# Hashed attention and two MLPs on one core: V-product layout, row-sum guard, prologue order and first MLP tile

### What is the reference?

```python
q_bits = einsum('bhsd,dk->bhsk', q, proj) > 0        # 6 bits a token; the same for k
mask = bucket(q_bits)[..., :, None] == bucket(k_bits)[..., None, :]
scores = where(mask, (q @ k.T) / sqrt(64), -1e9)
attn = exp(scores - scores.max(-1))
attn = attn / (attn.sum(-1) + 1e-9)
x = (attn @ v) laid out as (1536, 512)
h = x @ w_in1;  x = (h * tanh(softplus(h))) @ w_out1
h = x @ w_in2;  x = ((a0 + a1*h + a2*h^2 + a3*h^3) /
                     (1 + |b0|*|h| + |b1|*h^2 + 1e-6)) @ w_out2
```

### Which lines change?

- `pt_hi` and `pt_lo` are laid out by key tile and then by query tile, so that the moving operand of a V product is one run of 384 elements where it was three of 128. The writers (ScalarE, VectorE, GpSimd) now write three runs of 128 where they wrote one of 384.
- The 1e-9 guard of the row sums moves from VectorE (one operation a head) to ScalarE (one a pair).
- Prologue: the projection comes from the host already placed, in one transfer in place of four; its split is four operations in place of eight, and it stands ahead of the q and k splits. `k_lo` of pair 0 is formed by VectorE in place of GpSimd. The spread transfers of head (0,0) are issued part by part as their source is ready, then V, then its code, and only then q and k of pair 1, the spreads of head (0,1) and the coefficients. The bit products take q of both halves first, then k.
- At the end of the attention, VectorE does the first step of the MLP ahead of the last pair's first normalisation; `out_high` and `out_low` of that pair follow later on ScalarE and GpSimd.

```diff
-        pt_hi = sb("pt_hi", [P, 2, OT, 2, HALF], F32R, att)
-        pt_lo = sb("pt_lo", [P, 2, OT, 2, HALF], F32R, att)
+        pt_hi = sb("pt_hi", [P, 2, QT, OT, P], F32R, att)
+        pt_lo = sb("pt_lo", [P, 2, QT, OT, P], F32R, att)
...
+        def of_tile(parts, t, o):
+            return parts[:, t // OT, OT * o:OT * o + OT, t % OT, :]
+        def by_key(tile, tiles=OT):
+            return tile.rearrange("p (k q) -> p k q", k=tiles)
...  (sync)
+            sp.dma_start(pj[:].rearrange("p n m -> p (n m)"), proj).then_inc(pj_ld, 16)
             load_qk(0)
             sp.dma_start(tab[:], table).then_inc(tab_ld, 16)
-            for r in range(2):
-                for n in range(2):
-                    sp.dma_start(pj[r * D:(r + 1) * D, n * NBITS:(n + 1) * NBITS], proj).then_inc(pj_ld, 16)
+            for n in range(2):
+                sp.wait_ge(qk_hi, n + 1)
+                for part in ((0, 1), (3, 4))[n]:
+                    spread_part(0, part)
+                sp.wait_ge(qk_lo, n + 1)
+                spread_part(0, (2, 5)[n])
             load_v(0)
+            sp.wait_ge(code_ok, 1)
+            spread_code(0)
+            load_qk(1)
+            spread_head(0, 1)
+            spread_code(1)
             sp.dma_start(ab[:, 0:4], coef_a.partition_broadcast(P)).then_inc(c_ld, 16)
             sp.dma_start(ab[:, 4:6], coef_b.partition_broadcast(P)).then_inc(c_ld, 16)
-            sp.wait_ge(qk_hi, 2)
-            sp.wait_ge(qk_lo, 2)
-            spread_head(0, 0)
-            load_qk(1)
-            spread_head(0, 1)
-            sp.wait_ge(code_ok, 1)
-            spread_code(0)
-            spread_code(1)
...  (tensor)
                     z = mm(ps_o[:, 0:HALF], va[:, s, kt, :],
-                           y[:, c, :, kt // OT, kt % OT * P:(kt % OT + 1) * P],
+                           y[:, c, kt, :, :].rearrange("p t q -> p (t q)"),
...
-                for n in range(2):
-                    bit_sums(0, 0, n)
-                for n in range(2):
-                    bit_sums(0, 1, n, ps_t[:, 0, :])
+                for n in range(2):
+                    for half, bank in enumerate((ps_r, ps_t[:, 0, :])):
+                        bit_sums(0, half, n, bank)
...  (scalar)
+            def guard_sums(i):
+                act.wait_ge(ex_ok, QT * (2 * i + 2))
+                if not opening(i):
+                    act.wait_ge(wide_ok, i)
+                fn(rinv[:], rsum[:], ACT.Identity, bias=cst[:, 2:3]).then_inc(add_ok, 1)
...
-                    dst = y_f[:, o, :] if t == AWAY else of_tile(pt_hi, t)[:, o, :]
-                    fn(dst, ps_t[:, o, 0:HALF], ACT.Copy).then_inc(pth_ok, 1)
+                    dst = by_key(y_f[:, o, :]) if t == AWAY else of_tile(pt_hi, t, o)
+                    fn(dst, by_key(ps_t[:, o, 0:HALF]), ACT.Copy).then_inc(pth_ok, 1)
...
+                    if t == 3 and s == 1:
+                        guard_sums(i)
-            def head_tail():
-                out_high(PAIRS - 1, 0)
...  (first MLP step)
                     out_part(PAIRS - 1, 1, 1)
+                    out_high(PAIRS - 1, 0)
...  (vector)
-            def row_inverse(i, s):
-                h = 2 * i + s
-                dve.wait_ge(ex_ok, QT * h + QT)
-                nc.vector.tensor_scalar(rinv[:, :, s], rsum[:, :, s], 1e-9, None, ALU.add).then_inc(add_ok, 1)
-                if s == 1:
-                    dve.wait_ge(add_ok, h + 1)
-                    nc.vector.reciprocal(rinv[:], rinv[:]).then_inc(inv_ok, 1)
+            def row_inverse(i):
+                dve.wait_ge(add_ok, i + 1)
+                nc.vector.reciprocal(rinv[:], rinv[:]).then_inc(inv_ok, 1)
...
+                for n, (hi, lo, raw) in enumerate(((q_hi, q_lo, q_raw), (k_hi, k_lo, k_raw))):
+                    dve.wait_ge((q_ld, k_ld)[n], 16)
+                    dve.wait_ge(qk_hi, n + 1)
+                    stt(lo[:], raw[:], -SCALE if n == 0 else 1.0, hi[:].bitcast(F32),
+                        ALU.mult, ALU.subtract).then_inc(qk_lo, 1)
...
             def head_tail():
                 out_sum(PAIRS - 1, 1, 0)
-                normalise(PAIRS - 1, 0, ps_t[:, 0, :])
...  (first MLP step)
+                    normalise(PAIRS - 1, 0, ps_t[:, 0, :])
                     out_sum(PAIRS - 1, 1, 1)
                     normalise(PAIRS - 1, 1, ps_t[:, 1, :])
...  (gpsimd)
-                pool.wait_ge(k_ld, 16)
-                pool.wait_ge(qk_hi, 2)
-                tt(k_lo[:], k_raw[:], k_hi[:].bitcast(F32), ALU.subtract).then_inc(qk_lo, 1)
...
             def head_tail():
                 first_front(0, 0)
-                out_low(PAIRS - 1, 0)
...  (second MLP step)
+                    out_low(PAIRS - 1, 0)
                     out_low(PAIRS - 1, 1)
```

More of the change, by code:

```diff
@@ L54 @@
 XL = 2
-SETUP = 12
+SETUP = 7
 DIST = 128
@@ L110, in build @@
         tab = sb("tab", [P, P + 2], F32, att)
-        pj = sb("pj", [P, ROWS], F32, att)
+        pj = sb("pj", [P, 2, P], F32, att)
         pjm = sb("pjm", [P, 4, P], F32R, att)
@@ L208, in before @@
             return (i - 1, 1) if s == 0 else (i, 0)
-        def of_tile(parts, t):
-            return parts[:, t // OT, t % OT, :, :]
+        def of_tile(parts, t, o):
+            return parts[:, t // OT, OT * o:OT * o + OT, t % OT, :]
+        def by_key(tile, tiles=OT):
+            return tile.rearrange("p (k q) -> p k q", k=tiles)
         def lows(h, t):
@@ L311, in load_v, with spread_part @@
                 sp.dma_start(v_raw[:].rearrange("p s t d -> p (s t d)"), v[i]).then_inc(v_ld, 16)
+            def spread_part(s, part):
+                mine, low, high = slice(D * s, D * s + D), slice(0, D), slice(D, P)
+                dst, src = ((qb[low, s, :], q_hi), (qa[low, s, :], q_hi), (qb[high, s, :], q_lo),
+                            (kb[high, s, :], k_hi), (ka[low, s, :], k_hi), (kb[low, s, :], k_lo))[part]
+                sp.dma_start(dst.bitcast(F32), src[mine, :].bitcast(F32)).then_inc(spread[s], 16)
             def spread_head(i, s):
[L315 to L318, removed]
+                for part in range(6):
+                    spread_part(s, part)
             def spread_code(s):
@@ L400, in bit_sums @@
                 if half == 0:
-                    pe.wait_ge(qk_lo, 2 * i + (2 if opening(i) else n + 1))
+                    pe.wait_ge(qk_lo, 2 * i + n + 1)
                 if n == 0 and bank is ps_r and not opening(i):
@@ L594, in exp @@
                 act.wait_ge(mx_ok, n + 1)
+                if s == 0 and t == 0 and not opening(i):
+                    act.wait_ge(add_ok, i)
                 fn(prob[:, t % 3, :], prob[:, t % 3, :], ACT.Exp, bias=nmax[:, j:j + 1], scale=-1.0,
                    accum_out=rsum[:, t, s:s + 1]).then_inc(ex_ok, 1)
+            def guard_sums(i):
[3 more added lines that the diff above has]
+                fn(rinv[:], rsum[:], ACT.Identity, bias=cst[:, 2:3]).then_inc(add_ok, 1)
             def high_probs(i, s, t):
@@ L622, in prologue @@
             def prologue():
-                act.wait_ge(c_dve, 2)
+                act.wait_ge(c_dve, 1)
                 fn(cst[:, 3:4], cst[:, 0:1], ACT.Exp).then_inc(c_act, 1)
@@ L628, in prologue @@
                     fn(hi[:], raw[:], ACT.Copy, scale=-SCALE if n == 0 else 1.0).then_inc(qk_hi, 1)
-                act.wait_ge(c_ld, 32)
-                fn(ab[:, 6:8], ab[:, 4:6], ACT.Abs).then_inc(c_act, 1)
                 exp(0, 0, 0)
@@ L637, in head @@
                     ahead(exp, i, s, t + 2)
+                    if last(i, s) and t == 0:
+                        act.wait_ge(c_ld, 32)
+                        fn(ab[:, 6:8], ab[:, 4:6], ACT.Abs).then_inc(c_act, 1)
                     if last(i, s) and t == 4:
@@ L759, in tail @@
                 read_sums(1, CH - 1)
-            all_heads(act, prologue, head, head_tail)
+            all_heads(act, prologue, head, lambda: None)
             all_steps(act, step, tail)
@@ L796, in low_probs @@
                     dve.wait_ge(pth_ok, 2 * ((2 * i + s) * QT + t) + o + 1)
-                    tt(of_tile(pt_lo, t)[:, o, :], ps_t[:, o, 0:HALF], of_tile(pt_hi, t)[:, o, :].bitcast(F32),
+                    tt(of_tile(pt_lo, t, o), by_key(ps_t[:, o, 0:HALF]), of_tile(pt_hi, t, o).bitcast(F32),
                        ALU.subtract).then_inc(ptl_ok, 1)
@@ L814, in prologue @@
             def prologue():
-                nc.vector.memset(pjm[:].bitcast(F32), 0.0).then_inc(c_dve, 1)
                 nc.vector.memset(cst[:, 0:1], 2.0).then_inc(c_dve, 1)
@@ L818, in prologue @@
                 nc.vector.memset(cst[:, 1:2], 1.0 + 1e-6).then_inc(c_dve, 1)
[L819 to L836, removed]
+                dve.wait_ge(pj_ld, 16)
+                for n, sign in enumerate((-1.0, 1.0)):
+                    nc.vector.tensor_scalar(pjm[:, 2 * n, :], pj[:, n, :], sign, None, ALU.mult).then_inc(c_dve, 1)
+                dve.wait_ge(c_dve, 5)
+                for n, sign in enumerate((-1.0, 1.0)):
```

(20 more changed lines are left out.)

### Where does the old version spend its time?

One profiled execution on the slowest core, in us unless ns is written; L12 is line 12 of the kernel. 1 busy time (PEld: TensorE's weight loads), 2 busy tenths in 40 slices (PEclk: granted clock), 3 DMA queues, 4 the chain that ended last, 5 costly groups with the idle time before them and its releaser, 6 DMA issues.

```text
span 826.7 us, 14973 instructions
## 1 busy us (share of the span) xinstructions
PE 776.2 (94%) x4368; PEld 726.1 (88%) x4368; DVE 743.5 (90%) x863; ACT 615.3 (74%) x1249; POOL 618.8 (75%) x576
## 2 busy tenths in 40 slices
PE   1799999999999889999999999999899999999997
PEld 1799888988988888999999999987788999999995
DVE  2688998989986999999889889999999999998996
ACT  1588888888886776867576666788778778777774
POOL 3446776676653899999879879989987777776775
PEclk8799999999999999999999999999999999999999
DMA  7456647547340133000000002322201001001001
GB/s 190 110 126 154 162 93 176 145 110 180 80 113 1 39 114 103 1 1 1 2 0 0 0 1 64 90 64 65 77 1 39 1 1 38 0 0 38 0 0 39
DMA packets 35929, 50.00 MB, mean 60 GB/s; under 512 B 4144, under 2 KB 20656, under 8 KB 35888
## 3 DMA queue, kind: packets, MB, share of 16 engines
q1 hardware_dynamic: 35888, 49.50, 23.2%
HBM read 26.29 MB, written 3.15 MB: 36 GB/s over the span
## 4 chain that ended last, share of the span: by engine, by line
PE 35%; POOL 15%; DVE 12%; issue 3%; ACT 2%; POOLq 0%; DVEq 0%; ACTq 0%
DVE t_d L889 7%; PE bank L531 6%; PE bank L532 6%; PE bank L530 6%; POOL t_g L1017 4%; POOL t_u L1014 4%; POOL g_lo L1034 3%; PE bank L557 3%; PE bank L559 3%; PE bank L558 3%; PE bank L565 3%; PE bank L567 3%; PE bank L566 3%; POOL w_b L1051 2%; DVE t_g L892 2%
## 5 line engine op out<-in xcount | busy, mean ns | idle before, releaser
L1034 POOL TENSOR_TENSOR g_lo<-t_g,g_hi 128x384 fp32r<-128x384 f32 x128 | 132.3, 1033 | 71.7 <-ACT g_hi L702 71.7
L879 DVE RECIPROCAL t_d<-t_d 128x384 f32<-128x384 f32 x64 | 162.6, 2541 | 6.5 <-ACT t_d L681 6.4
L889 DVE RECIPROCAL t_d<-t_d 128x384 f32<-128x384 f32 x64 | 162.4, 2538 | 1.3 <-POOL t_d L1026 1.3
L782 DVE TENSOR_SCALAR_CACHE_REDUCE prob<-ps_s 128x768 f32<-128x768 f32 x96 | 91.5, 953 | 21.3 <-PE ps_s L430 19.8
L595 ACT ACTIVATE prob<-prob,nmax 128x768 f32<-128x768 f32 x96 | 90.2, 940 | 26.0 <-DVE prob L782 25.7
L532 PE MATMUL bank<-x_hi,w_b 128*128 (+1 forms) x320 | 107.9, 337 | 0.0
L702 ACT ACTIVATE g_hi<-t_g 128x384 fp32r<-128x384 f32 x128 | 66.8, 522 | 55.2 <-DVE t_g L892 52.9
L531 PE MATMUL bank<-x_lo,w_b 128*128 (+1 forms) x320 | 107.9, 337 | 0.0
L530 PE MATMUL bank<-x_hi,w_b 128*128 (+1 forms) x320 | 107.8, 337 | 0.0
L797 DVE TENSOR_TENSOR pt_lo<-ps_t,pt_hi 128x384 fp32r<-128x384 f32 x160 | 81.4, 550 | 11.8 <-ACT pt_hi L607 11.1
L1017 POOL TENSOR_TENSOR t_g<-t_h,t_u 128x384 f32<-128x384 f32 x64 | 84.1, 1315 | 9.2
(11 more groups left out here) (124 smaller groups left out, 2312.5 us busy)
## 6 DMA issues: line engine op xcount, KB each, us to landing
w_raw<-moe_w_in_dram SPq DMA_DIRECT2D x32, 256.0 KB, 2.7
w_raw<-moe_w_out_dram SPq DMA_DIRECT2D x32, 256.0 KB, 2.6
q_raw<-q_dram SPq DMA_DIRECT2D x8, 384.0 KB, 4.3
k_raw<-k_dram SPq DMA_DIRECT2D x8, 384.0 KB, 4.7
v_raw<-v_dram SPq DMA_DIRECT2D x8, 384.0 KB, 4.1
qb<-q_hi SPq DMA_DIRECT2D x16, 192.0 KB
qa<-q_hi SPq DMA_DIRECT2D x16, 192.0 KB
qb<-q_lo SPq DMA_DIRECT2D x16, 192.0 KB
```

What stands on the lines that cost most here:

```text
L782: nc.vector.tensor_scalar(prob[:, t % 3, :].rearrange("p (o k) -> p o k", o=2), ps_s[:, t % 2, :, 0:HALF], MASKED, FAR, ALU.min, ALU.min, ...
L879: nc.vector.reciprocal(t_d[:, j, :], t_d[:, j, :]).then_inc(rc_ok, 1)
L889: nc.vector.reciprocal(t_d[:, j, :], t_d[:, j, :]).then_inc(rc_ok, 1)
L1034: tt(g_lo[:, f % 4, :], t_g[:, f % 2, :], g_hi[:, f % 4, :].bitcast(F32), ALU.subtract).then_inc(gl_ok, 1)
```

### How long did it take before?

| | |
|---|---|
| Median of 3 runs | 828.07 us (828.0 to 828.39) |
| The profiled execution: own time, span of its trace | 828.5 us, 826.7 us |
| PE, DVE, ACT, POOL busy over the span | 94%, 90%, 74%, 75% |
| First of the 6 spread transfers of head (0,0) issued | 8.16 us |
| First bit product of TensorE | 8.80 us |
| `code` of pair 0 scaled by GpSimd, start | 13.60 us |
| `k_hi` of pair 0 ready | 6.10 us |
| PE, DVE, ACT, POOL busy from 120 to 180 us | 57.76, 54.37, 51.12, 42.13 us of 60 |
| POOL busy from 300 to 320 us, PE busy from 345 to 365 us | 19.43 and 20.00 us of 20 |

### Did it help?

New time over old: 0.9891, so faster.

| | before | changed |
|---|---|---|
| Median time | 828.16 us (828.0 to 828.39, 4 runs) | 818.66 us (818.34 to 820.56, 4 runs) |
| Ratio | | 0.9891, 95% interval 0.9875 to 0.9906 |
| Span of the profiled execution | 826.7 us | 816.6 us |
| First scores of TensorE | 25.07 us | 15.51 us |
| First widening of the inverse, `rwide` (end of pair 0) | 54.09 us | 49.54 us |

The kernel became 9.5 us faster. The rows of the table are the same events in both traces, and their differences tell where: 9.56 us ahead at the first scores, 4.55 us ahead after pair 0, 10.05 us after pair 7, 9.97 us at hidden tile 1 and 10.1 us at the end. So of the 9.56 us won ahead of the first scores 4.55 us were left after pair 0, the seven pairs behind it gave 5.5 us, and the boundary to the MLP gave nothing.

The account below looks back on a forecast made before the run. DMA alone was taken to bound the prologue, a nearly full TensorE the pairs, a full GpSimd the boundary. Gains of 6.5, 2.5 and 3 us sum to 12 us, so 816 us, 8 times in 10 between 810.5 and 822.5 us.

Parts of the forecast that it names:

- three terms: The predicted gains: 6.5 us in the prologue, 2.5 us in the eight pairs, 3 us at the boundary.
- the guard of the row sums: Eight pairs: it holds VectorE for 939 ns a head; 2.5 us in all counted as gain.
- TensorE waits little for VectorE; of 1.9 us a pair I count 0.3 us: Eight pairs: TensorE is nearly full, so little of VectorE's guard time was counted, 2.5 us in all.
- The prologue: First scores near 16 us instead of 25.07, next pair's k bit products not before some 30.5 us; 6.5 us gain.
- The boundary: End of attention: GpSimd starts hidden tile 1 about 3.5 us earlier, 3 us counted; 2.21 us output-product wait goes.
- The layout: V products in the pairs: 351 ns beside 350 ns for a one-run score product, so no gain there.
- The rival, writers that pay for three runs: ScalarE and VectorE writes: some 50 ns a run, attention 16 us longer, kernel near 832 us; slower at all 0.07.

### Why was the prediction right, and where it was not?

The kernel went from 828.16 to 818.66 us; 816 us was forecast, with a range of 810.5 to 822.5 us. The direction and the total held, but all three terms were off, one too low by 3.0 us, two too high by 2 to 3 us each, and they made up for each other: that the sum came within 2.7 us is in part luck.

**The main cause is the guard of the row sums, and it was under-sized.** The prediction gave 2.5 us to the eight pairs, by the step "TensorE waits little for VectorE; of 1.9 us a pair I count 0.3 us". That step failed. Before the change, the guard ran on VectorE for 1.26 to 1.29 us in the second head of most pairs, TensorE then waited 0.69 to 0.82 us for the low probabilities, and the seven later pairs took 208.49 us; changed, they took 202.99 us, 5.5 us less. With the guard alone put back on VectorE the kernel took 825.59 us, 6.9 us more, of which 6.4 us lay in those pairs. The mean of 939 ns hid that the guard of the first head took about 0.60 us with no such wait behind it, while that of the second made TensorE wait some 0.75 us. The idle time ahead of the transposes, 3.0 us in four pairs, all for VectorE's low parts, was the number to read: it gives 0.75 us a pair, where each of these pairs became 0.77 to 0.90 us shorter. The two agree only roughly. One such wait, taken from the start of the last score product to the start of the transposes, cost 1.04 us in place of 0.18 us, so 0.86 us and not the 0.69 us of idle time; and the idle time ahead of the V products grew from 1.7 to 2.9 us in the same stretch.

The length of the guard was not its work but GpSimd's: in the second head it started within 0.1 us of a GpSimd operation and ended with it. With the guard on VectorE and that one GpSimd operation moved to a later query tile, the guard took 0.16 us and the kernel 818.94 us, as fast as with the guard on ScalarE. The Trainium skill, page "SBUF — State Buffer", section "Who interferes with whom", says that a VectorE `tensor_scalar` may use a port pair shared with GpSimd, and that whoever comes second is blocked until the first is done. The traces agree: 0.16 us alone, 1.24 to 1.29 us beside a GpSimd operation of 1.29 us that started 0.03 to 0.08 us earlier.

**The prologue was over-sized.** The first scores came at 15.51 us, as forecast (near 16 us). The prediction then let the k bit products of the next pair (k times the projection, on TensorE) come at 30.5 us and counted 6.5 us; they came at 32.69 us, and 4.55 us were left after the first pair. With the whole old prologue put back the kernel took 822.35 us, 3.7 us more. Two steps failed. The transfers of both heads landed at 25.09 us and not at 24 us, 0.6 us earlier than before. And only the k products were followed: TensorE comes to the q products first, waited 3.27 us for them, and after that had a granted clock of 0.57 from 28.6 to 32 us, with a product every 0.32 us in place of 0.17 us until about 31.4 us. With the q and k products issued one query tile later the wait was 0.49 us, the clock stayed at 1.00 from 25 to 34 us, the k products came at 30.73 us, and the kernel took 816.37 us; so some 2.3 us of what the earlier start had given was lost to that wait and clock. The first pair then ended 6.9 us ahead of the kernel before, near the 6.5 us forecast. How much of the 2.3 us is the wait and how much the clock was not measured apart, nor were the 2.7 us that were still missing from 9.56 us. The Trainium skill, page "TensorE: Matmul & The Clock Gate", section "What's actually happening", holds that the throttled clock is the default and activity releases it; the trace agrees in that the lower level, 1.2 GHz, followed an idle stretch.

**The boundary gave nothing in place of 3 us.** The prediction said that, with clamp and reciprocal ahead of the normalisation, GpSimd could start hidden tile 1 about 3.5 us earlier. That product of GpSimd came 9.97 us earlier, but the end of the attention had come 10.05 us earlier, so nothing was gained; and the 2.21 us wait ahead of the first output product, which was to go, was still 1.91 us. What failed is that only VectorE's order was followed. ScalarE's order still had the last sums ahead of the exponential of tile 1: one waits for the last V product until 258.01 us, the other for the normalisation, which now stood behind a reciprocal of 2.55 us. The exponential, ready at 256.31 us, ran at 260.41 us. With those two ScalarE operations moved behind it, it ran at 256.07 us and the kernel took 816.61 us, 2.1 us less. So the forecast gain of 3 us was there for the most part, but it needed one edit more.

**The layout was read rightly.** A V product took 351 ns before, beside 350 ns for a score product that reads one run, and 351 ns after; with the old layout alone put back the kernel took 819.38 us. The rival, writers that pay for three runs, did not appear: they took 491 and 550 ns after, 490 and 550 ns before. Whether the layout is worth exactly zero is open below 0.7 us, since pair 0 ended up to 1.3 us apart in profiled executions of kernels with the same prologue.

The parts do not add up exactly. Guard, prologue and layout undone one at a time lose 6.9, 3.7 and 0.7 us, 11.3 us in all, against 9.5 us. Some of it is pair 0: with the guard put back, or the old layout, its granted clock from 22 to 34 us was 0.72 and 0.73 against 0.86, and it ended 1.1 and 1.0 us later. The clock is not the whole of that: with the guard on VectorE but clear of GpSimd it was 0.86, and pair 0 still ended 1.1 us later, behind a wait of 3.97 us for the q split where the changed kernel has 3.27 us. And with all but the guard changed the seven pairs took 209.37 us, 0.9 us more than before; the six waits ahead of the transposes were 5.2 us together there and 4.5 us before. Why they were longer is open. The boundary part was not undone alone; that it gave nothing rests on the two traces, and that it could give on the moved ScalarE operations.

### What carries over to other kernels?

When one engine is full, sum the idle time ahead of its groups by releaser and divide by the number of rounds: 3.0 us in four pairs pointed at the guard and gave its price to within some 0.15 us a pair, and no average of the guard itself tells it. Compare start with start around one such wait to get the rest. When a small VectorE operation from SBUF to SBUF has a scattered duration, look at what GpSimd runs beside it; to move either of them is enough. When work is brought forward, follow every consumer in its own engine's program order, and the next thing that the brought-forward engine will wait for: here the boundary lost 2.1 us to an order on ScalarE, and the prologue 2.3 us to a wait for a split on GpSimd and the clock behind it.

### What did the hardware show that was not expected?

The guard, 128x6 elements, took between 0.16 and 1.29 us by what GpSimd was doing. Not every small VectorE operation is held up so: in the changed kernel the reciprocal of 128x12 elements ran wholly within a GpSimd operation of 1.29 us in six pairs (at 164.72 us in one that lasted from 164.62 to 165.90 us) and took 0.21 to 0.22 us there, as it did with GpSimd idle (0.22 us at 252.22 us).

The granted clock dropped to the 1.2 GHz level after one idle stretch of 3.27 us of TensorE, in the middle of dense work, and was 0.57 from 28.6 to 32 us. After an idle stretch of 1.91 us at the boundary it was 0.67 from 266 to 269 us in the changed kernel, while with the bit products moved it stayed at 1.00 there behind an idle stretch of 1.89 us (TensorE busy 2.11 of 4 us from 262 to 266 us). GpSimd was busy for 2.86 of the 3 us there in the changed kernel, and no cost can be seen: from the last widening to the end the two kernels took 564.1 and 564.2 us. The column of the granted clock is best read beside the spacing of the products: with the whole old prologue put back it says 1.00 from 22 to 34 us, after 11.64 us of idle time, yet the score products start every 0.32 us there until 27.61 us, as at 1.2 GHz.
